# Reordering the opening of a fused attention and two-layer kernel on all engines

## What was changed

The order of the work in the opening of every engine is changed:

- Loads: the constants are cut into a part that is loaded after tile 1's operands, and the key rows, which only GpSimd's `put_positions` reads, loaded later by themselves. Tile 2's operands get a buffer of their own (`early2`), so their loads wait for nothing; weight pieces come later.
- TensorE: tile 2's scores (and tile 3's first half) go to the banks 4 and 5 or to the score banks, ahead of tile 0's hidden product; most of the warming products are gone. A buffer now holds only one parity of a tile's keys, so each head's scores of tiles 2 and 3 are two products of 128 columns instead of one of 256. Tile 0's hidden product is made in another order: all passes with the high weights first, then those with the low weights. Other tiles' hidden products start once the high part of their input is there.
- ScalarE, VectorE, GpSimd: the pieces of the weights and some steps of tiles 2 and 3 change places. Piece 3's low part moves from VectorE to GpSimd. Sums of tile 3 are inverted ahead of the product of tile 1's gate, and GpSimd's pieces 4 to 7 are spread anew around the scalings of tile 3. GpSimd's subtraction of a `w_in` piece is cut into four instructions of 256 columns.

```diff
@@ -68,8 +68,7 @@
-C_IDENT, C_OWNQ, C_OWNK, C_PREVK, C_KEYS = 0, 128, 256, 384, 512
-C_POWER = C_KEYS + 2 * P
+C_IDENT, C_OWNQ, C_OWNK, C_PREVK, C_POWER = 0, 128, 256, 384, 512
 E_Q = ((0, 1, 4, 5), (13, 14, 15, 16))
 E_K = ((2, 3, 6, 7), (9, 10, 11, 12))
@@ -77,7 +76,8 @@
 ACT_GAINS = tuple(n for n in range(CM, 8) if n not in POOL_GAINS)
 C_GAIN = C_POWER + 1
-C_COLS = C_GAIN + C1
+C_KEYS = C_GAIN + C1
+C_COLS = C_KEYS + 2 * P
@@ -147,6 +147,7 @@
         unit = at("unit", SPARE + 4608, [P, P], F32R)
         early = [at(f"early{g}", W_AT0 + 4 * E_SLOTS * P * g, [P, E_SLOTS, P]) for g in range(2)]
+        early2 = [at(f"early2_{g}", OUT1 + 40960 + 4096 * g, [P, 8, P]) for g in range(2)]
         stage = at("stage", W_AT0 + 8 * E_SLOTS * P, [P, STAGES, PIECE])
@@ -190,9 +191,9 @@
             return st_odd[PAIRS.index(n) % 2] if c % 2 else st_even[j]
-        const_in = sem("const_in")
+        const_in, keys_in = sem("const_in"), sem("keys_in")
         stage_in = [sem(f"stage_in{n}") for n in range(STAGES)]
-        early_in = [[sem(f"early_in{n}{g}") for g in range(2)] for n in range(2)]
+        early_in = [[sem(f"early_in{n}{g}") for g in range(2)] for n in range(EARLY)]
         qk_in = [sem(f"qk_in{n}") for n in range(2)]
         v_in = [sem(f"v_in{n}") for n in range(2)]
@@ -252,8 +253,15 @@
         s_view, h_view = (x.rearrange("p a (b s k) -> p (a b) s k", b=2, s=2) for x in (scores, ps_h))
+        spare_view = banks[:, 4:6, :].rearrange("p a (b s k) -> p (a b) s k", b=2, s=2)
+
+        def a_is(a, tiles):
+            return isinstance(a, int) and a in tiles
+
         def score_view(a, g):
+            if a_is(a, (2, 3)) and g == 0:
+                return spare_view
             return h_view if isinstance(a, int) and a < 2 and g else s_view
@@ -272,7 +280,7 @@
         def win_lo(n):
-            return (win_lo_pool, win_lo_pool, win_lo_dve, win_lo_dve)[n], (1, 2, 1, 2)[n]
+            return (win_lo_pool, win_lo_pool, win_lo_dve, win_lo_pool)[n], (1, 2, 1, 3)[n]
         def qk_units(a, g):
@@ -340,10 +348,10 @@
             def load_early(t, g):
-                n, into = t % 2, early[g]
-                wait(sp, scores_ready, 2 * (t - 1) + g + 1 if t > 1 else 0)
-                into = into[:, 0:E_MASK, :] if n == 0 else into[:, E_MASK + 1:E_SLOTS, :]
-                sp.dma_start(into.rearrange("p s k -> p (s k)"), early_d[t - 1, g]).then_inc(early_in[n][g], 16)
+                if t == 3:
+                    sp.wait_ge(scores_ready, 2 + g + 1)
+                into = (None, early[g][:, E_MASK + 1:E_SLOTS, :], early2[g], early[g][:, 0:E_MASK, :])[t]
+                sp.dma_start(into.rearrange("p s k -> p (s k)"), early_d[t - 1, g]).then_inc(early_in[t][g], 16)
             def load_qk(t, g):
@@ -389,25 +397,26 @@
                 load_first(0, E_MASK + 1)
                 load_first(1, E_MASK)
-                sp.dma_start(const[:, :], const_d).then_inc(const_in, 16)
                 load_early(1, 0)
                 load_early(1, 1)
+                sp.dma_start(const[:, 0:C_KEYS], const_d[:, 0:C_KEYS]).then_inc(const_in, 16)
                 load_piece(0)
+                load_early(2, 0)
+                load_v(0, 0)
                 load_piece(1)
-                load_v(0, 0)
+                load_early(2, 1)
                 load_piece(2)
-                load_early(2, 0)
                 load_piece(3)
+                load_v(1, 1)
+                sp.dma_start(const[HD:P, C_KEYS:C_COLS], const_d[HD:P, C_KEYS:C_COLS]).then_inc(keys_in, 16)
+                load_early(3, 0)
                 load_piece(4)
-                load_early(2, 1)
-                load_piece(5)
                 for g in range(2):
                     load_last_k(g)
+                load_piece(5)
+                load_early(3, 1)
                 load_piece(6)
-                load_v(1, 1)
-                load_early(3, 0)
                 load_piece(7)
-                load_early(3, 1)
                 load_qk(4, 0)
                 load_v(2, 0)
@@ -553,7 +562,7 @@
                 for _ in range(n):
-                    mm(ps_x2[:, 0:P], solu[:, 0, 0:P], solu[:, 0, 0:P], start=True, stop=True)
+                    mm(ps_x[:, 0:P], solu[:, 0, 0:P], solu[:, 0, 0:P], start=True, stop=True)
             def first_scores(g):
@@ -564,18 +573,28 @@
                 last.then_inc(scores_ready, 1)
-            def early_scores(a, g):
+            def early_scores(a, g, heads=range(4)):
                 u = 2 * a + g
-                pe.wait_ge(early_in[a % 2][g], 16 * (a // 2 + 1))
-                wait(pe, selected, u if u > 4 else u - 1)
-                into = ps_h if a < 2 and g else scores
-                for i in range(4):
+                pe.wait_ge(early_in[a][g], 16)
+                if a != 2 or g:
+                    pe.wait_ge(selected, u - 1 if a != 2 else u - 2)
+                into = ps_h if a < 2 and g else banks[:, 4:6, :] if a > 1 and g == 0 else scores
+                for i in heads:
                     at = into[:, i // 2, i % 2 * 256:(i % 2 + 1) * 256]
-                    even, odd = E_K[0][i], E_K[1][i]
-                    keys = early[g][:, even:odd + 1:odd - even, :]
-                    last = mm(at, early[g][:, E_Q[a % 2][i], :], keys, start=True, stop=True)
-                last.then_inc(scores_ready, 1)
+                    if a == 1:
+                        even, odd = E_K[0][i], E_K[1][i]
+                        keys = early[g][:, even:odd + 1:odd - even, :]
+                        last = mm(at, early[g][:, E_Q[1][i], :], keys, start=True, stop=True)
+                        continue
+                    other = early[g][:, E_MASK + 1:E_SLOTS, :] if a == 2 else early[g][:, 0:E_MASK, :]
+                    of_odd = [n - E_MASK - 1 for n in (E_Q[1][i], E_K[1][i])]
+                    queries = early2[g][:, E_Q[0][i], :] if a == 2 else other[:, of_odd[0], :]
+                    for odd in range(2):
+                        keys = early2[g][:, E_K[0][i], :] if odd == 0 else other[:, of_odd[1], :]
+                        last = mm(at[:, odd * P:(odd + 1) * P], queries, keys, start=True, stop=True)
+                if heads[-1] == 3:
+                    last.then_inc(scores_ready, 1)
             def qk_scores(a, g):
@@ -632,15 +651,39 @@
                 last.then_inc(x_ready, 1)
+            def first_pass(c, l, r, n):
+
+                return mm(ps_h[:, n, :], xt[l][:, c, :], win[r][:, c, n * 512:(n + 1) * 512],
+                          start=c == 0 and l == 0 and r == 0, stop=c == CM - 1 and r == 1)
+
+            def first_of_hi(chunks):
+
+                for c in chunks:
+                    pe.wait_ge(win_hi, c + 1)
+                    for l in range(2):
+                        if c == 0 and l == 1:
+                            pe.wait_ge(x_done, 1)
+                        for n in range(2):
+                            first_pass(c, l, 0, n)
+
+            def first_of_lo():
+
+                for n in range(2):
+                    for c in range(CM):
+                        if n == 0:
+                            pe.wait_ge(*win_lo(c))
+                        last = first_pass(c, 0, 1, n)
+                    last.then_inc(h_ready, 1)
+
             def hidden(t, n, odd, chunks=range(CM)):
-                if n == 0 and chunks[0] == 0:
-                    pe.wait_ge(x_done, t + 1)
+                if n == 0:
+                    pe.wait_ge(x_hi, t + 1)
                     wait(pe, solu_done, t)
                 for c in chunks:
-                    if is_at(t, 0) and n == 0:
-                        pe.wait_ge(*win_lo(c))
                     for k, (l, r) in enumerate(PASSES):
+                        if n == 0 and c == 0 and k == 2:
+                            pe.wait_ge(x_done, t + 1)
                         last = mm(ps_h[:, n, :], xt[l][:, c, :], win[r][:, c, n * 512:(n + 1) * 512],
                                   start=c == 0 and k == 0, stop=c == CM - 1 and k == 2)
@@ -778,27 +821,28 @@
                 first_scores(0)
                 first_scores(1)
-                keep_warm(6)
                 early_scores(1, 0)
+                early_scores(1, 1)
                 pe.wait_ge(const_in, 16)
                 transpose_probs(0, 0)
-                early_scores(1, 1)
+                early_scores(2, 0, range(0, 2))
                 transpose_probs(0, 1)
-                keep_warm(4)
+                early_scores(2, 0, range(2, 4))
                 attend(0, 0)
-                early_scores(2, 0)
+                early_scores(2, 1)
                 pe.wait_ge(selected, 4)
-                hidden(0, 0, 0, range(0, 1))
+                pe.wait_ge(x_hi, 1)
+                first_of_hi(range(0, 2))
                 transpose_probs(1, 0)
-                hidden(0, 0, 0, range(1, CM))
-                hidden(0, 1, 0)
+                first_of_hi(range(2, CM))
+                first_of_lo()
                 transpose_probs(1, 1)
-                early_scores(2, 1)
```

(61 more changed lines are left out.)

## What the kernel has to compute

```python
# attention: q, k, v are [4, 8, 576, 64]; causal window of 128, ALiBi slopes
scores = q @ k.T / sqrt(64)
scores = where(0 <= i - j < 128, scores - slope[head] * (i - j), -1e9)
attn = exp(scores - max); attn /= attn.sum(-1) + 1e-9
x = (attn @ v)                                # 2304 tokens x 512
# first layer: w_in 512 x 1024, w_out 1024 x 512
h = x @ w_in
solu = h * exp(h - h.max(-1)) / (sum + 1e-9)
ln = (solu - mean) / sqrt(var + 1e-6) * g_ln
x = ln @ w_out
# second layer: w_gate, w_val 512 x 1536, w_out 1536 x 512
out = (silu(x @ w_gate) * (x @ w_val)) @ w_out
```

## Baseline

| | |
|---|---|
| time, median of 3 | 717.57 us |
| the profiled execution | 717.54 us, span 715.6 us |
| PE busy | 708.2 us (99%) |
| DVE / ACT / POOL busy | 477.4 / 410.4 / 391.2 us |
| chain that ended last | PE 94%, DMA 3%, DVE 2% |
| granted TensorE clock | 1.00 |

### Its profile

The page is one execution under the profiler, slowest core; times in us unless marked ns, Lnnn a source line. Parts: engine busy times, 40 slices in busy tenths (PEclk is TensorE's granted clock), DMA queues, the critical chain, the costliest instruction groups (busy, mean ns, idle before and its releaser), DMA issues.

```text
span 715.6 us, 12902 instructions
## 1 busy us (share of the span) xinstructions
PE 708.2 (99%) x4718; PEld 678.1 (95%) x4718; DVE 477.4 (67%) x848; ACT 410.4 (57%) x842; POOL 391.2 (55%) x400
## 2 busy tenths in 40 slices
PE   8999999999999999999999999999999999999998
PEld 7879999999999998999999999999999999999998
DVE  5987777767777777746966554645555699754650
ACT  6997777677777776674634343344433487245340
POOL 3785554544455455885848976849566947300000
PEclk9999999999999999999999999999999999999999
DMA  8826654655555435224223423505226765896812
GB/s 321 293 104 220 218 210 177 201 197 207 194 177 189 177 133 179 84 95 154 89 104 107 168 95 107 184 30 185 85 101 243 266 231 193 319 324 207 278 67 89
DMA packets 57562, 125.25 MB, mean 175 GB/s; under 512 B 4768, under 2 KB 31136, under 8 KB 57504
## 3 DMA queue, kind: packets, MB, share of 16 engines
q1 hardware_dynamic: 55392, 121.33, 48.3%
q10 hardware_dynamic: 2112, 3.15, 1.3%
HBM read 75.04 MB, written 34.21 MB: 153 GB/s over the span
## 4 chain that ended last, share of the span: by engine, by line
PE 94%; DMA 3%; DVE 2%; ACT 0%; issue 0%; POOL 0%; SPq 0%; POOLq 0%
PE banks L693 37%; PE banks L854 18%; PE banks L679 15%; PE banks L644 12%; PE banks L630 4%; DMA early<-in_early 2%; PE banks L665 2%; PE banks L596 2%; PE banks L597 2%; PE banks L615 1%; PE banks L577 1%; DMA ln_bits<-solu 1%; PE banks L613 0%; DVE stats L1260 0%; PE banks L663 0%
## 5 line engine op out<-in xcount | busy, mean ns | idle before, releaser
L693 PE MATMUL banks<-xs_hi,w_hi 128*128 128x384 f32 x504 | 169.5, 336 | 0.0
L693 PE MATMUL banks<-xs_hi,w_lo 128*128 128x384 f32 x504 | 169.3, 336 | 0.0
L693 PE MATMUL banks<-xs_lo,w_hi 128*128 128x384 f32 x504 | 169.1, 336 | 0.0
L693 PEld LDWEIGHTS banks<-xs_hi,w_hi 128*128 128x128 f32 x504 | 94.7, 188 | 0.5 <-DVE xs_lo L1291 0.3
L693 PEld LDWEIGHTS banks<-xs_lo,w_hi 128*128 128x128 f32 x504 | 94.7, 188 | 0.0
L693 PEld LDWEIGHTS banks<-xs_hi,w_lo 128*128 128x128 f32 x504 | 94.7, 188 | 0.0
L679 PE MATMUL banks<-lnt_hi,wout_hi 128*128 128x256 f32 (+1 forms) x288 | 85.2, 296 | 0.0
L854 PE MATMUL banks<-lot_hi,wo_hi 128*128 128x384 f32 x252 | 84.7, 336 | 0.0
L854 PE MATMUL banks<-lot_hi,wo_lo 128*128 128x384 f32 x252 | 84.5, 335 | 0.0
L854 PE MATMUL banks<-lot_lo,wo_hi 128*128 128x384 f32 x252 | 84.4, 335 | 0.0
L872 ACT ACTIVATE g_sum<-banks 128x384 f32<-128x384 f32 x84 | 41.2, 490 | 74.6 <-PE banks L693 58.5
(11 more groups left out here) (116 smaller groups left out, 1723.4 us busy)
## 6 DMA issues: line engine op xcount, KB each, us to landing
lot_raw<-unit_scratch SPq DMA_DIRECT2D x63, 384.0 KB, 4.7
qk_raw<-in_qk SPq DMA_DIRECT2D x28, 768.0 KB, 4.1
unit_scratch<-st_sums SPq DMA_DIRECT2D x18, 576.0 KB, 4.8
ln_bits<-solu SPq DMA_DIRECT2D x30, 256.0 KB, 2.5
fold_bits<-fold SPq DMA_DIRECT2D x28, 256.0 KB, 2.3
unit_scratch<-st_even SPq DMA_DIRECT2D x18, 384.0 KB, 2.5
unit_scratch<-st_odd SPq DMA_DIRECT2D x18, 384.0 KB, 3.2
w_raw<-in_wb SPq DMA_DIRECT2D x12, 512.0 KB, 3.5
```

What stands on the lines that cost most here:

```text
L693: last = mm(ps[n % 2], w_of[l][:, k * P:(k + 1) * P], x_of[r][:, k * HALF:(k + 1) * HALF], start=start and k == 0 and i == 0, stop=k == 1 ...
```

## Expected

TensorE was taken to set the pace from tile 3 on; its 1.9 + 1.2 + 1.1, some 4 us, was cut by ScalarE and GpSimd to 2.2 us off 717.57. Predicted: 715.4 us, range 713.6 to 717.7.

## Measured

New time over old: 1.0048, so close to no change.

The kernel after took 721.51 us (median of 5, 720.32 to 722.15) against 717.57 us (median of 5, 717.0 to 719.7): ratio 1.0048, 95% interval 1.0031 to 1.0064. It is slower, by nearly 4 us. The ratio is formed from all runs, so it is not the quotient of the two medians. The profiled execution is the fastest of the five: it lies 2.8 us above the profiled one of before, so about 1.2 us of the median's loss is seen in no trace.

What follows compares the result with a forecast made beforehand.

Steps and rivals of the forecast that it cites:

- some 4 us on TensorE alone: Opening, TensorE: 1.9 us from earlier scores, 1.2 us and 1.1 us from waits gone, before other engines' limits.
- The wait of 1.08 us ahead of tile 2's hidden product: Opening, TensorE: its wait for the low part of that product's input should go, counted as 1.1 us.
- ScalarE "only reordered": Opening, ScalarE: same work in another order, so its stream should end 1.5 to 2.5 us earlier by closed gaps.
- GpSimd's cap: GpSimd: 1.4 to 2.4 us more work, two 2.38 us pieces behind tile 3's last scaling, limit the gain near 2 us.
- counter case: First output product waits some 3 us for GpSimd's last weight piece: about 719.5 us; slower by over 0.3% had chance 0.12.

## Afterwards

### Why the prediction was wrong

The prediction was 715.4 us, 2.2 us under before, with a range of 713.6 to 717.7; the kernel took 721.51.

**The main cause.** The change makes two pieces of the first layer's output weights late (a piece is a quarter of `w_out`, split into a high and a low part), and both delay the same thing, tile 4's scaling on GpSimd. It starts 3.08 us later (62.33 against 59.25 us). The second output product of step 3 starts 3.05 us later (67.12 against 64.07 us), and from there to the end both kernels take the same time (651.4 and 651.5 us).

- On ScalarE piece 7, 2.3 us of work, now stands directly ahead of the copy of tile 1's transposed norm, for which TensorE waits; VectorE's variance and GpSimd's factor and scaling follow from there. Put into the kernel before by itself, this move cost 1.95 us (720.29 against 718.34, ratio 1.0035), with a wait of 2.02 us on TensorE.
- On GpSimd piece 6 now stands behind tile 3's last scaling, so that two pieces, 4.69 us, precede the splitting of the second half of tile 4's operands. Put into the kernel before by itself, this move cost 3.65 us (721.62 against 717.97, ratio 1.0055, interval 1.0043 to 1.0067). That is as much as the whole change, but it holds something that the kernel after does not show: in its trace tile 4's scaling was 2.03 us late, and a transfer behind it, which the second output product waits for, took 3.93 us, where it took 2.77 us before and 2.75 us after. In two more traces in which GpSimd's list ended last it took 2.92 and 3.10 us. An estimate of what GpSimd's late pieces cost, from these figures, is 2.0 us for the scaling and up to 0.3 us for the transfer.

The two overlap in time, and their costs do not add. In the profiled execution of the kernel after ScalarE's road ended last, by 0.50 us: so long did GpSimd wait for the variance. Undoing ScalarE's move there shortened TensorE's wait of 3.35 us ahead of that transposition to 1.04 us, but left a ratio of 1.0027, since GpSimd's pieces then held the first output product until 55.5 us and tile 4's scaling still started at 62.03 us.

**What was right.** Tile 2's scores did fit ahead of tile 0's hidden product, and tile 1's hidden product started 0.76 us earlier (30.57 against 31.33 us). The step "some 4 us on TensorE alone" was already too large there. 1.9 us of scores had left the later part, but the first load of operands landed 0.5 us later in this execution (TensorE's first scores at 4.78 against 4.29 us), tile 1's transposition waited 0.71 us for GpSimd's scaling, and tile 1's hidden product now waited 0.38 us itself. The wait of 1.08 us ahead of tile 2's hidden product, which was to go as well, was replaced by one of 1.48 us for VectorE just ahead of it; that product ended only 0.4 us earlier.

**The step that failed: ScalarE "only reordered", so its stream ends earlier by its closed gaps.** The prediction counted ScalarE's busy time (4.97 of 5 us) and took the order for free. What matters is what stands directly ahead of a copy that TensorE waits for. Before, piece 7 was made ahead of three other steps; that copy came right behind tile 3's exponential. After, ScalarE idled 1.39 us at 44.8 us, waiting for tile 1's factor, and then made piece 7 when it had work that others needed. The copy started at 51.46 us instead of 48.14 us, and TensorE's 3.35 us of waiting was the result. There was no slack there at all: even with the copy moved back ahead of piece 7, TensorE's weight loads waited 1.44 us for it.

**The term that was mis-sized: GpSimd's cap.** The prediction did see the two pieces behind the last scaling, and priced them by the first output product, as a cap on the gain (in its counter case, a wait of 3 us and a time of 719.5 us). It left out what GpSimd does next. The splits for tiles 4 and 5, the factor and tile 4's scaling all stand in line behind the pieces. GpSimd's busy share of the whole span, 55%, says nothing of this; from 50.73 to 62.33 us its list had half a microsecond of idle time (0.50 us, ahead of the factor). With piece 6 late alone, TensorE's weight loads waited 1.47 us for weights and 2.22 us more for tile 4's scaled scores.

**What was ruled out as the main cause.** Inverting tile 3's sums early costs VectorE 1.6 us: its addition of four numbers per partition took 1.79 us instead of 0.16, and it ended with GpSimd's piece (37.91 + 2.38 = 40.29 us; the addition at 40.31 us). The Trainium skill, SBUF - State Buffer, "Who interferes with whom", has a rule for this: VectorE in a 2-port mode and GpSimd hold a shared pair of ports in turn, whole instruction by whole instruction, and `tensor_scalar` can enter such a mode. The trace agrees with that rule; no run shows which mode the addition was in. The blocked addition is part of the chain in the profiled execution of the kernel after, and with the inversion moved behind the blocking piece the stretch up to step 3's second output product was 0.5 us shorter. But the timed runs gained nothing (722.04 us, ratio 1.0057). A lowered clock is ruled out as well: with the long wait filled by idle products the mean granted clock was 0.999 to 1.00 in all six runs, and the median 721.61 us.

**What stays open.** With ScalarE's copy ahead of piece 7, the inversion moved and piece 6 given to VectorE, the ratio was still 1.0018 (interval 1.0009 to 1.0027), 1.3 us. In its trace the start of step 3's second output product was at 65.21 us, 1.1 us later than before, and the chain ran through ScalarE's piece 7, which was still late, and the copies behind it. That this is the rest of the cause is argued from the trace and was not tried. The other reading, that the rest comes from the new order of the loads and the first scores, was not tested either. Open is also the 1.2 us by which the median of the kernel after lies above its profiled execution.

### What to carry to other kernels

Work that only has to be done by some time is best put where its engine would idle, and never directly ahead of something that the bottleneck waits for; a move of 2.4 us of such work made the kernel 3.65 us slower here, on an engine that is busy 55% of the span. When an engine's list is reordered, follow each moved item to the next thing that another engine waits for behind it, and on to the one after that: the first wait found is not the last. Two late chains of nearly the same length hide each other, so undoing one gives little, and each must be put alone into the kernel before to be priced. That price can hold something of its own: here about 1.2 us of the 3.65 us goes with a transfer that was slower in that kernel's trace than in those of before and after. A single trace shows where time goes; executions of the same opening started one and the same instruction up to 0.8 us apart, ahead of any edit, so gains below that are read from the same trace's own mark or from timed runs.

### What the runs showed of the hardware

In two traces, of VectorE and GpSimd the one that started second was slowed. VectorE subtracted a `w_in` piece (1024 columns, both inputs in SBUF) while GpSimd scaled tile 1's scores. In the kernel after VectorE began first:

```profile
18.83 1.38 DVE L1328 TENSOR_TENSOR win_lo<-stage,win_hi 128x1024 fp32r<-128x1024 f32 x1 [0.26 <-ACT win_hi L917]
...
19.06 2.05 POOL L1592 TENSOR_TENSOR fold<-fold,pinv 128x512 f32<-128x512 f32 x1
```

With piece 6 moved to VectorE, GpSimd happened to begin first:

```profile
18.21 1.04 POOL L1599 TENSOR_TENSOR fold<-fold,pinv 128x512 f32<-128x512 f32 x1
...
18.60 1.73 DVE L1328 TENSOR_TENSOR win_lo<-stage,win_hi 128x1024 fp32r<-128x1024 f32 x1 [0.23 <-ACT win_hi L917]
```

The scaling takes 1.04 us or 2.05, the subtraction 1.73 us or 1.38, with starts that differ by a few tenths of a microsecond between the two executions. The Trainium skill, SBUF - State Buffer, "Who interferes with whom", states that a VectorE instruction with two SBUF inputs contends with GpSimd's reads and that the order of issue decides who waits; these two traces agree.

Where GpSimd's subtraction of 1024 columns was cut into four of 256, an addition of VectorE beside it that took 1.42 us before (at 16.48 us) took 0.35 us after (at 17.40 us). That the cut is the reason was not tested by itself. The two pieces then took 5.57 us instead of 4.68.

The mean granted clock was 0.997 to 0.998 in four of five timed runs of the kernel after (721.49 to 722.15 us), and 0.999 or more in all runs with TensorE's long wait undone or filled. With the inversion of tile 3's sums moved alone, which leaves the long wait, it was 0.995 to 0.997 in five of six (721.54 to 724.42 us). A mean below 1 says only that the clock was for some time below its full level of 2.4 GHz; no trace caught the stretch.
